# Handing the stores of the block sums from SyncE to ScalarE in a gated attention and FFN kernel

## The edit

`write_S`, eight transfers of a unit's sums on SyncE's queue, is replaced by `write_sums` on ScalarE's, four transfers of one half at a time, at fixed slots (`SUMS`): both halves of the first unit in (-2, 10), the second unit's in (0, 0) and (0, 1), the third's in (0, 12) and (0, 13), and those of a later unit b in slots 10 and 11 (the last: 12 and 13) of u = b-2, each after `g_high` of the slot. On SyncE's queue the next unit's alpha goes directly behind `write_e` for the first three units; for the third that means that its key ends are issued ahead of alpha and of the sums.

```diff
+SUMS = {(-2, 10): ((0, 0), (0, 1)), (0, 0): ((1, 0),), (0, 1): ((1, 1),), (0, 12): ((2, 0),), (0, 13): ((2, 1),)}
+for _b in range(3, UNITS):
+    SUMS[_b - 2, 10 if _b < UNITS - 1 else 12] = ((_b, 0),)
+    SUMS[_b - 2, 11 if _b < UNITS - 1 else 13] = ((_b, 1),)
...
+        def write_sums(eng, b, h):
+            t0 = TROWS[h][0]
+            eng.wait_ge(s_red, ROWS * (b + 1))
+            if b:
+                eng.wait_ge(s_S[0], 32 * b)
+                eng.wait_ge(s_S[1], 32 * b)
+            else:
+                eng.wait_ge(s_dzero, 16 * PAIRS)
+            for i in range(4):
+                dst = d_p[t0 + i * ROWS:t0 + (i + 1) * ROWS].rearrange("j p c i -> (p c) j i")
+                src = sSh[b % 2][i:P:4, h, 0:ROWS * ROWS].rearrange("p (j i) -> p j i", j=ROWS)
+                eng.dma_start(dst[:, :, i * ROWS:(i + 1) * ROWS], src).then_inc(s_So, 16)
...
-            def write_S(b):
...
                     write_k(b)
                     write_q(b)
-                    if b >= 2:
+                    if b >= 3:
                         if unit_ok(b + 1):
                             next_alpha(b + 1)
-                        write_S(b)
                     write_e(b)
+                    if b < 3:
+                        next_alpha(b + 1)
                     if b == 0:
                         load_tm(n)
                     load_kS(n)
...
-                    if b < 2:
-                        next_alpha(b + 1)
-                        write_S(b)
                     load_S(n)
...
                 if u < 0:
                     outputs(u + 1, s)
+                for b, h in SUMS.get((u, s), ()):
+                    write_sums(act, b, h)
                 if u >= 0 and s == FS - 1:
                     finish(u)
```

## The computation

```python
for t in range(S):
    state = alpha[:, :, t, :, None] * state + np.einsum('bhd,bhe->bhde', k[:, :, t], v[:, :, t])
    y[:, :, t] = np.einsum('bhd,bhde->bhe', q[:, :, t], state)
...
x = attn_out.transpose(0, 2, 1, 3).reshape(B * S, H * D)
h = x @ w_in
g = np.where(h >= 1, h, np.where(h <= -1, 0.0, (h + 1) ** 2 / 4.0))
x = g @ w_out
...
h = x @ w_in2
return (h * np.clip(h + 3.0, 0.0, 6.0) / 6.0) @ w_out2
```

## Where the time went without the edit

| | |
|---|---|
| median of 3 runs | 1042.49 us (1041.11 to 1043.43) |
| profiled execution, its time | 1040.29 us |
| its span | 1038.5 us |
| PE / DVE / ACT / POOL busy | 947.4 / 597.7 / 438.4 / 252.8 us |
| PE's first feed-forward product (line 595) starts | 99.21 us |
| PE busy in 0 to 104 us | 32.2 us |
| PE busy in 104 to 208 us | 94.3 us |
| PE busy in 208 to 1038 us | 821.8 us |
| PE's first `intra` of the second unit (line 537, at_ps<-pT,vv) | starts 119.83 us, after products that leave it no long gap |
| PE busy and granted clock, 172 to 178 us | 2.53 of 6 us, 1.00 |
| PE busy and granted clock, 178 to 184 us | 6.00 of 6 us, 0.72 |
| PE busy and granted clock, 184 to 190 us | 4.58 of 6 us, 1.00 |
| PE's waits for DVE pT, 208 to 560 us | 4.6 us in all |

### Its profile

One profiled execution on the slowest core, in us unless ns is written; L12 is line 12 of the kernel. 1 busy time (PEld: TensorE's weight loads), 2 busy tenths in 40 slices (PEclk: granted clock), 3 DMA queues, 4 the chain that ended last, 5 costly groups with the idle time before them and its releaser, 6 DMA issues.

```text
span 1038.5 us, 24096 instructions
## 1 busy us (share of the span) xinstructions
PE 947.4 (91%) x9864; PEld 921.0 (89%) x9864; DVE 597.7 (58%) x1177; ACT 438.4 (42%) x849; POOL 252.8 (24%) x296
## 2 busy tenths in 40 slices
PE   0146998999999999999999999999999999999998
PEld 0145987889999899999999999999999999999998
DVE  6767796877768768758744376333333333333332
ACT  1112554445554455554555554333333333333333
POOL 5454333515125144223201154010101011010000
PEclk9999999999999999999999999999999999999999
DMA  9485754344543453443234042000000000000000
GB/s 229 124 162 154 130 129 124 75 127 85 112 116 78 89 140 75 109 100 64 67 89 101 2 126 72 1 23 1 24 1 24 1 24 1 24 2 23 1 23 24
DMA packets 164910, 74.62 MB, mean 72 GB/s; under 512 B 132864, under 2 KB 150976, under 8 KB 164800
## 3 DMA queue, kind: packets, MB, share of 16 engines
q1 hardware_dynamic: 161296, 69.54, 28.1%
q10 hardware_dynamic: 3504, 3.54, 1.7%
HBM read 51.12 MB, written 20.74 MB: 69 GB/s over the span
## 4 chain that ended last, share of the span: by engine, by line
PE 76%; issue 7%; DVE 6%; POOL 6%; DMA 2%; SPq 2%; ACT 1%; ACTq 0%; POOLq 0%; DVEq 0%
PE h_ps L595 12%; PE acc_ps L595 12%; PE h_ps L597 11%; PE h_ps L596 11%; PE acc_ps L597 11%; PE acc_ps L596 11%; DVE prod L817 2%; PE at_ps L537 2%; POOL ba L1014 2%; POOL x_mid L1008 2%; PE at_ps L483 1%; PE at_ps L502 1%; PE at_ps L516 1%; DVE St L878 1%; SPq L303 1%
## 5 line engine op out<-in xcount | busy, mean ns | idle before, releaser
L941 DVE SCALAR_TENSOR_TENSOR h_ps<-g,h_ps 128x384 f32<-128x384 f32 x256 | 143.8, 562 | 272.8 <-ACT g L738 177.9
L661 ACT ACTIVATE g_hi<-h_ps 128x384 fp32r<-128x384 f32 x256 | 125.8, 492 | 174.2 <-DVE h_ps L941 174.2
L738 ACT ACTIVATE g<-h_ps,half_bias 128x384 f32<-128x384 f32 x128 | 74.5, 582 | 170.2 <-PE h_ps L597 170.1
L595 PE MATMUL h_ps<-x_hi,wa_hi 128*128 128x384 f32 x384 | 133.6, 348 | 3.6 <-DVE g_lo L947 3.5
L595 PE MATMUL acc_ps<-g_hi,wb_hi 128*128 128x384 f32 x384 | 135.1, 352 | 0.6 <-DVE wb_lo L898 0.6
L597 PE MATMUL h_ps<-x_hi,wa_lo 128*128 128x384 f32 x384 | 129.9, 338 | 0.0
L596 PE MATMUL h_ps<-x_lo,wa_hi 128*128 128x384 f32 x384 | 129.8, 338 | 0.0
L597 PE MATMUL acc_ps<-g_hi,wb_lo 128*128 128x384 f32 x384 | 129.1, 336 | 0.0
L596 PE MATMUL acc_ps<-g_lo,wb_hi 128*128 128x384 f32 x384 | 129.1, 336 | 0.0
L597 PE MATMUL acc_ps<-wa_hi,g_lo 128*128 128x384 f32 x384 | 128.3, 334 | 0.0
L595 PE MATMUL h_ps<-x_hi,wb_hi 128*128 128x384 f32 x384 | 128.3, 334 | 0.0
(11 more groups left out here) (129 smaller groups left out, 1786.7 us busy)
## 6 DMA issues: line engine op xcount, KB each, us to landing
pT<-d_p SPq DMA_DIRECT2D x32, 168.0 KB, 3.0
x_mid<-in_k SPq DMA_DIRECT2D x32, 144.0 KB, 3.4
d_k<-x_mid SPq DMA_DIRECT2D x16, 288.0 KB, 2.5
d_e<-prod SPq DMA_DIRECT2D x16, 288.0 KB, 2.7
tm<-d_q SPq DMA_DIRECT2D x64, 72.0 KB, 2.5
tm<-d_k SPq DMA_DIRECT2D x64, 72.0 KB, 2.5
kS<-d_e SPq DMA_DIRECT2D x64, 72.0 KB, 2.5
ba<-in_alpha SPq DMA_DIRECT2D x30, 144.0 KB, 3.6
```

Of the source, the lines that this page charges most:

```text
L595: nc.tensor.matmul(out_ap, hi_l, hi_r, start=start, stop=False, skip_group_check=True)
L661: return nc.scalar.activation(dst, src, ACT.Copy, **kw)
L738: nc.scalar.activation(g[:, s % 2, :], h_ps[:, s % HBANKS, 0:U], ACT.Relu, bias=half_bias[:, 1:2], scale=1.0).then_inc(s_sq, 1)
L941: nc.vector.scalar_tensor_tensor(full, g[:, s % 2, :], ops[0], full, ops[1], ops[2]).then_inc(s_g, 1)
```

## Timing with the edit

Slower: a run takes 0.54% more time than it did.

The changed kernel takes 1048.24 us (1046.96 to 1051.24) against 1041.99 us of the kernel before: ratio 1.0054, 95% interval 1.0037 to 1.0072. By the ratio it is 5.6 us slower (the two medians lie 6.25 us apart), where 1.7 us faster was forecast. The profiled execution was the longest of the four, 1051.24 us, so its span of 1049.4 us shows more than the typical loss.

A forecast was written before the change was run, and what follows sets the result against it. TensorE is busy 99% of the time from 208 us on, so the gain must come before that. Opening, fourth unit's start and second unit: -4.5 - 6.5 + 9.3 = -1.7 us, or 1040.8 us, between 1033 and 1047.

The forecast's parts named there:

- late sums of the second unit: Second unit: last issue of its sums ends near 119.5 us, load starts near 123, 8 us later; loss about 8 us.
- 1.3 by the clock: Second unit: 1.3 us more loss if TensorE's clock falls after the late load as it did at 178 us.
- gain in the opening: Opening: first unit's sums leave at about 38 instead of 48.91 us, VectorE's waits of 3.58 and 2.53 go; gain about 4.5 us.
- 1.5 us for sums and alpha travelling ahead of the first tokens: Opening: cost of sums and alpha travelling beside the stores of q, k and key ends and ahead of the first tokens.
- gain at the fourth unit's start: Key ends issued at about 164.5 instead of 173.23 us, VectorE's wait of 8.98 us nearly goes; gain about 6.5 us.
- 1.4 us "after": Fourth unit's start: some 1.4 us that TensorE lost after the 3.5 us and the 1.7 us by the clock.
- The steady units stay as they are: Steady units: no change, since their sums are issued two slots after the last row, long before their use.

## Afterwards

### Why the prediction was wrong

The kernel was forecast 1.7 us faster and came out 5.6 us slower. The cause that decides the outcome, the late sums of the second unit, was foreseen; three other terms failed, two gains and a cost put at nothing.

- **The main cause was foreseen, and its size nearly.** The second unit's sums leave late: ScalarE issues them in slots (0, 0) and (0, 1), behind `g_high` of steps 3 and 4, so SyncE starts the load of pT at 121.03 us instead of 114.66. TensorE wants it at 119.83 us. `intra` starts 4.7 us later (124.54 us), the additions, whose kS is queued behind that load, 6.2 us later (126.73 and 120.58), and ScalarE's gate of step 6, behind products at half clock, 8.1 us later (131.31 and 123.21). The load was forecast 8 us later and came 6.4 us later; forecast in all were 9.3 us, of which 1.3 by the clock. With this part alone the kernel was 7.3 us slower (ratio 1.0070, 1.0049 to 1.0091); the whole change cost 5.6 us. That ScalarE issues at all isn't what makes the gap: the two gates that stand directly behind the issues come only 1.6 and 1.4 us later. Issued before the feed-forward begins, the same transfers left no gap at `intra`, but held up the first feed-forward product by 3.8 to 5.8 us, depending on the kernel whose trace it is compared with, and the kernel was 4.8 us slower in all. So the late load makes the gap, and a place where it isn't late has a price of its own.
- **The gain in the opening failed: -4.5 us forecast, none measured** (with the first unit's sums and alpha moved alone: ratio 1.0006, 0.9991 to 1.0022). The step that failed is the 1.5 us for sums and alpha travelling ahead of the first tokens; it was 4.2 us in that kernel and 4.6 in the whole change. The two waits of 6.1 us on VectorE did go. But alpha's four issues took 3.20 us instead of 1.81 and put the tokens' issue from 43.97 to 46.66 us, the tokens then took 3.8 us to land (median) instead of 2.2, and the first transposes came at 52.46 instead of 47.82 us. The place in SyncE's wait for the stores was too short for alpha: the tokens could be issued at 43.97 us and alpha's issues ended at 46.56. Of 6.1 us gained and 4.2 lost, 1.7 us are left on VectorE at 66 us and 1.2 at the first feed-forward product in that kernel's trace, and the measured times show no gain. I also did not see that ScalarE would stand at the sums, and issue for 7.24 us, ahead of its weight splits, which moved from 24 to 46.65 us and held VectorE up for 7.10 us. That was hidden behind the late tokens: with the sums put behind the splits the transposes still came at 51.94 us and the kernel took 1041.05 us (ratio 0.9994, 0.9981 to 1.0007).
- **The gain at the fourth unit's start was mis-sized: -6.5 us forecast, -2.6 measured** (ratio 0.9975, 0.9959 to 0.9992, with the third unit's sums and key ends moved alone). The forecast counted the end of three losses: TensorE's gap of 3.5 us, the clock of 0.72 behind it for 1.7 us, and 1.4 us "after". VectorE's wait of 8.98 us fell to 1.27 us, and the gap and the slow stretch behind it went. But the 1.4 us were TensorE's wait for VectorE's carry, which stayed (2.22 us before, 1.86 with this part alone). The issuing on ScalarE, which the forecast left out here, is followed by waits of VectorE of 2.56 and 1.78 us for the gates behind it, which were not there before; TensorE's wait of 1.72 us for ScalarE's copy of acc_ps is new as well. And the clock was 0.72 again from 190 to 196 us, which is 1.7 us; whether this part brought that about stays open.
- **"The steady units stay as they are" failed: 0 forecast, 3.1 us lost** (ratio 1.0030, 1.0018 to 1.0041, with the sums of the units 3 to 7 moved alone). I looked at when the sums are needed, and not at what ScalarE does next. Four issues hold ScalarE for 2.6 to 3 us, the gate and the join of the next slot come later, `keep` waits behind them in VectorE's order, and TensorE's `intra` has no lead there: a new wait of 0.93 us at 311.37 us, where the feed-forward's own lead of three steps is of no help. Such waits are 1.9 us of the loss from 250 to 600 us (5.4 us against 3.5).
- **The sum.** The parts alone give 7.3 + 0.6 - 2.6 + 3.1 = 8.4 us, the whole 5.6 us (3.9 to 7.5). Each part carries an interval of 1.2 to 2.2 us to either side, so the difference of 2.8 us isn't explained and need not be real. The forecast's error is 7.3 us (from -1.7 to 5.6). By the parts alone the opening was 5.1 us worse than forecast, the fourth unit's start 3.9 and the steady units 3.1, and the second unit 2.0 us better.
- TensorE's half clock: the trace shows `intra` of 0.92 us at a granted clock of 1.00, and of 1.52 us at 0.50 behind the gap, where the clock stays at 0.50 up to 132 us. The Trainium skill, "TensorE: Matmul & The Clock Gate", Part 1, gives the engine's activity gate two states, 1.2 GHz when it has been idle and 2.4 GHz when busy. The trace agrees: 0.50 is the first and 1.00 the second, and the engine had stood for 4.62 us.

### What to carry to other kernels

A transfer handed from a queue engine to a compute engine is paid for in that engine's program order: ask what stands behind it, and how much lead the next consumers have, not only when the data is needed. Moving a bulk load into a wait helps only if its issues end before the wait does; here they ended 2.6 us after it and delayed the small load that everybody waits for. And a store that a load on another queue waits for holds up whatever is queued behind that load.

### What the runs showed of the hardware

- Issues of 18 KB, made of 48-byte rows, take long. Four held ScalarE for 2.58 to 3.85 us. Eight took 7.24 to 7.37 us, 0.9 us each, while SyncE was issuing 288 KB stores and alpha, and on SyncE in the kernel before 5.31 to 6.37 us. SyncE's issues are slower there too: four loads of alpha took it 3.20 to 3.30 us to issue beside the eight of ScalarE, and 1.81, 1.82 and 2.39 us the first three times in the kernel before. That one issuer slows the other is likely from this, but no run changes it alone.
- The Trainium skill, "DMA: Bandwidth & Descriptors", section "Issuing engines are not separate DMA queues", says that a second issuing engine saves only the time to start the transfers, and calls that time usually small. Here it was not small: 7.37 us of issuing against 4.1 us to landing (median of the eight, when they were issued before the feed-forward). The same section of the Trainium skill also says that the transfers of all issuers share the DMA engines. The token loads, 2.2 us to landing before and 3.8 us beside sums and alpha, fit that but don't show it, since alpha's loads stood ahead of them on their own queue.
- Profiled executions differ in places where the kernels are the same. The first feed-forward product started at 98.89, 99.97, 100.81 and 100.90 us in the profiled executions of four kernels that do the same up to there, which is as much as two of the four parts are worth. And at 144 to 164 us, behind the second unit, the clock fell below 0.9 for one or two stretches of 4 us in five of the eight profiled executions, not in that of the kernel before. So a gain or loss of 1 to 2 us can't be read off two traces alone.
